# The second tile's w_in products ahead of the last turn, and the last two value runs side by side

**Trace summary.** The page is one execution under the profiler, slowest core; times in us unless marked ns, Lnnn a source line. Parts: engine busy times, 40 slices in busy tenths (PEclk is TensorE's granted clock), DMA queues, the critical chain, the costliest instruction groups (busy, mean ns, idle before and its releaser), DMA issues.

```text
span 733.3 us, 11027 instructions
## 1 busy us (share of the span) xinstructions
PE 727.1 (99%) x3784; PEld 578.4 (79%) x3784; DVE 555.2 (76%) x1013; ACT 472.1 (64%) x843; POOL 278.8 (38%) x248
## 2 busy tenths in 40 slices
PE   9999999999999999999999999999999999999997
PEld 4676777767777888888888888888888888888886
DVE  6887887878777888899888988976756646566555
ACT  6877787878767888776667777854353434435241
POOL 6544455545423544000000079449535516144210
PEclk9999999999999999999999999999999999999999
DMA  6555645543101333000000000001211102111103
GB/s 164 136 153 143 158 118 129 140 105 86 55 0 59 89 113 87 1 0 0 0 0 0 1 0 1 30 29 30 57 30 30 31 28 58 30 30 29 30 30 143
DMA packets 34929, 43.10 MB, mean 59 GB/s; under 512 B 4144, under 2 KB 23296, under 8 KB 34880
## 3 DMA queue, kind: packets, MB, share of 16 engines
q1 hardware_dynamic: 34560, 41.95, 21.2%
q10 hardware_dynamic: 320, 0.53, 0.3%
HBM read 26.61 MB, written 3.15 MB: 41 GB/s over the span
## 4 chain that ended last, share of the span: by engine, by line
PE 98%; DVE 1%; issue 0%; DVEq 0%
PE y_ps L1430 18%; PE t_ps L1323 9%; PE o_ps L1341 8%; PE y_ps L1469 6%; PE h_ps L1357 6%; PE y_ps L1470 6%; PE y_ps L1471 6%; PE h_ps L1359 6%; PE h_ps L1358 6%; PE s_ps L1309 5%; PE s_ps L1313 5%; PE r_ps L1443 3%; PE r_ps L1442 3%; PE r_ps L1441 3%; PE h_ps L1441 2%; PE h_ps L1443 2%
## 5 line engine op out<-in xcount | busy, mean ns | idle before, releaser
L1430 PE MATMUL y_ps<-g_hi,slot 128*128 128x512 f32 x384 | 126.3, 390 | 0.0
L566 POOL TENSOR_SCALAR probs<-probs,row_inv 128x768 f32<-128x768 f32 x96 | 87.7, 918 | 98.6 <-DVE row_inv L1030 98.1
L724 ACT ACTIVATE probs<-probs,least 128x768 f32<-128x768 f32 x96 | 89.9, 937 | 16.6 <-DVE probs L1025 15.9
L1025 DVE TENSOR_SCALAR_CACHE_REDUCE probs<-s_ps 128x768 f32<-128x768 f32 x96 | 91.7, 956 | 3.8 <-PE s_ps L1313 1.9
L1174 DVE TENSOR_TENSOR y_sum<-y_ps,y_sum 128x512 f32<-128x512 f32 x84 | 56.8, 686 | 36.7 <-PE y_ps L1471 36.7
L1430 PEld LDWEIGHTS y_ps<-g_hi,slot 128*128 128x128 f32 x384 | 72.1, 188 | 15.8 <-DVE g_lo L1134 0.7
L1323 PE MATMUL t_ps<-ident,probs 128*128 128x128 f32 x576 | 82.5, 278 | 0.1
L1357 PE MATMUL h_ps<-x_hi,slot 128*128 (+1 forms) x192 | 75.1, 391 | 0.0
L1430 PE MATMUL y_ps<-g_lo,slot 128*128 128x512 f32 x192 | 74.7, 389 | 0.0
L1358 PE MATMUL h_ps<-x_lo,slot 128*128 (+1 forms) x192 | 74.7, 389 | 0.0
L1359 PE MATMUL h_ps<-x_hi,slot 128*128 (+1 forms) x192 | 74.7, 389 | 0.0
(11 more groups left out here) (183 smaller groups left out, 1860.0 us busy)
## 6 DMA issues: line engine op xcount, KB each, us to landing
w_raw<-in_moe_w_in SPq DMA_DIRECT2D x32, 256.0 KB, 2.7
w_raw<-in_moe_w_out SPq DMA_DIRECT2D x32, 256.0 KB, 2.8
raw<-in_q SPq DMA_DIRECT2D x16, 192.0 KB, 3.2
v_nat<-in_v SPq DMA_DIRECT2D x16, 192.0 KB, 3.7
raw<-in_k SPq DMA_DIRECT2D x15, 192.0 KB, 3.5
k_main<-q_main SPq DMA_DIRECT2D x15, 192.0 KB, 2.6
k_cross<-q_main SPq DMA_DIRECT2D x15, 192.0 KB, 3.0
q_cross<-q_main SPq DMA_DIRECT2D x15, 192.0 KB
```

Source lines behind the costliest of these rows:

```text
L566: nc.gpsimd.tensor_scalar(probs[j % 4][:, :], probs[j % 4][:, :], row_inv[:, r:r + 1], 1.0, ALU.mult, ALU.mult).then_inc(normed, 1)
L724: nc.scalar.activation(probs[r][:, :], probs[r][:, :], ACT.Exp, scale=-1.0, bias=least[:, r:r + 1], accum_out=row_sum[:, r:r + 1]).then_in ...
L1025: nc.vector.tensor_scalar(probs[r][:, :], s_ps[j % 2][:, 0:SEQ], MASKED, None, ALU.min, ALU.min, accum_out=least[:, r:r + 1]).then_inc(cla ...
L1430: last = mm(y_ps[d][:, :], still, moving, start=(f == 0 and a == 0), stop=(f == FT - 1 and a == 2))
```

**Timings so far.**

- median of 3 runs: 735.54 us (735.2 to 736.23)
- the profiled execution, its time: 735.01 us
- its span in the trace: 733.3 us
- TensorE matmul busy: 727.1 us (99%)
- VectorE busy: 555.2 us (76%)
- ScalarE busy: 472.1 us (64%)
- GpSimd busy: 278.8 us (38%)
- granted TensorE clock: 1.00
- chain that ended last: PE 98%, DVE 1%

**Reference program.**

```python
mask = q_bucket[:, :, :, None] == k_bucket[:, :, None, :]
scores = np.where(mask, scale * np.matmul(q, k.transpose(0, 1, 3, 2)), -1000000000.0)
attn = np.exp(scores - np.max(scores, axis=-1, keepdims=True))
attn = attn / (np.sum(attn, axis=-1, keepdims=True) + 1e-09)
x = np.matmul(attn, v)                  # then heads side by side: 1536 x 512

h = x @ w_in                            # first MLP: 512 -> 2048
P = a[0] + a[1] * h + a[2] * h * h + a[3] * h * h * h
Q = 1.0 + np.abs(b[0]) * np.abs(h) + np.abs(b[1]) * h * h
x = (P / (Q + 1e-06)) @ w_out           # 2048 -> 512

h = x @ w_in2                           # second MLP
out = (h * np.clip(h + 3.0, 0.0, 6.0) / 6.0) @ w_out2
```

**Patch.** In TensorE's order, the second MLP tile's products (`hidden(1, 0, 0, 1)`) move from behind the turn of the last tile (`NTILE - 1` = 95) to ahead of it, and the first value run of the last pair (`weigh(PAIRS - 1, 0, ...)`) moves from ahead of this turn to behind it, next to the second value run. ScalarE reads the second tile ahead of its copy of tile 95, and splits the first value run's result behind the second tile's seed. VectorE makes the second tile's denominator ahead of its copy of tile 95 and its numerator and division behind it, and takes the value run's low part only after these. No work is added or taken away.

```diff
@@ ScalarE
             read_h(0, 0, 0)
             take_turned(NTILE - 2)
             seed(0, 0)
-            upper_x(2 * PAIRS - 2)
+            read_h(0, 1, 1)
             take_turned(NTILE - 1)
             upper_g(0, 0, 0)
-            read_h(0, 1, 1)
             seed(1, 1)
+            upper_x(2 * PAIRS - 2)
             upper_x(2 * PAIRS - 1)
@@ VectorE
             numerator(0, 0)
             take_turned(NTILE - 2)
             divide(0, 0)
+            denominator(1, 1)
             take_turned(NTILE - 1)
+            numerator(1, 1)
+            lower_g(0, 0, 0)
+            divide(1, 1)
             lower_x(2 * PAIRS - 2)
             dve.wait_ge(pt_act_made, NTILE)
             dve.wait_ge(x_ready, 2 * PAIRS - 1)
             dve.sem_inc(y_free, 3)
-            lower_g(0, 0, 0)
-            denominator(1, 1)
-            numerator(1, 1)
             lower_x(2 * PAIRS - 1)
             dve.wait_ge(x_ready, 2 * PAIRS)
             dve.sem_inc(y_free, 1)
-            divide(1, 1)
@@ TensorE
             hidden(0, 0, 0, 0, (KT - 1,))
             turn_probs(NTILE - 2)
+            hidden(1, 0, 0, 1)
+            turn_probs(NTILE - 1)
             weigh(PAIRS - 1, 0, tuple(range(TILES)))
-            turn_probs(NTILE - 1)
-            hidden(1, 0, 0, 1)
             weigh(PAIRS - 1, 1, tuple(range(TILES)))
```

**Effect.** Change in run time: +0.18%.

The changed kernel takes 736.83 us (median of 22 runs, 735.51 to 739.1), the kernel before 735.33 us beside it (22 runs, 734.67 to 736.6). The ratio is 1.0018, with a 95% interval of 1.0011 to 1.0025: slower by 1.3 us, between 0.8 and 1.8. The ratio is not that of the medians, which lie 1.50 us apart. The lowest times differ by 0.84 us. Of the 22 times of the changed kernel five lie above the highest of the kernel before (736.6) by more than 1 us: 737.97, 737.98, 738.96, 739.06 and 739.1. The last three have a mean granted clock of 0.997, 0.998 and 0.998, the other nineteen of 0.999 or 1.000.

A forecast was written before the change was run, and what follows sets the result against it. The prediction took TensorE, busy without a gap where the change acts, to bound the kernel. It added 0.8 us, from a 0.86 us stall in the turn of tile 95, to 735.54: 736.3 us, range 735.4 to 737.2.

The forecast's parts named there:

- the switch between kinds of work: Turn of tile 95 on TensorE: 0.81 us behind the value run, 0.66 behind w_in products; saves some 0.1 us at best.
- The value run of 4.02 us covered VectorE's copy: Before tile 95's turn: w_in products (2.74 us) replace the 4.02 us run, so TensorE comes before VectorE's copy ends at 216.93.
- The stall is 0.86 us: Second half of tile 95's turn waits from 216.07 to 216.93; third tile's products start at 225.35 against 224.58, 0.8 us later.
- Nothing gives it back: Behind the third tile's first products, work runs back to back as before; nobody waited for the second tile's earlier division.
- The copy of tile 95 stays in time for the second value run: VectorE's copy of tile 95 is done at 220.35, the second value run would start at 221.3: holds by 1 us.
- The way to a slower kernel through this copy: Tile 95's copy slips behind ScalarE's late read; second value run stalls 1 us too: about 737.4 us; chance of slower 0.11.
- A difference within 0.2%: Whole kernel: forecast 736.3 us, 735.54 plus 0.8; chance 0.85, against faster 0.04 and slower 0.11.

**Why the prediction was right.**

The forecast was 736.3 us, 0.8 over the kernel before; measured were 736.83 us against 735.33, a ratio of 1.0018 (1.0011 to 1.0025). The main cause is the one that was forecast: TensorE now comes to the second half of the last turn, that of tile 95, before VectorE has emptied its bank, and waits 0.93 us for VectorE's copy of tile 94. The stretch from the first tile's products to the third's, both of the first MLP, grew from 15.85 to 16.69 us in the profile, by 0.84 us. With this copy alone moved ahead of the first tile's numerator, the wait was gone, the stretch took 15.79 us, and the kernel 734.82 us against 735.11 (0.9993, 0.9983 to 1.0002).

The steps of the forecast in bold, each with what the runs showed:

- **TensorE has no gap here, so a reorder can save only the switch between kinds of work, some 0.1 us.** Right in kind, and too low by half. The forecast counted the turn, which took 0.81 us behind a value run and takes 0.66 behind products. The second value run saves as much again, 3.87 us behind another value run for 4.02 behind products. So the ceiling was about 0.3 us. With the early copy the stretch was only 0.06 us shorter than before, because the second value run took 4.09 us there: it started 0.25 us behind the end of VectorE's copy of tile 95, which is a likely cause and not a shown one.
- **The value run of 4.02 us covered VectorE's copy; products of 2.74 us do not.** Right. TensorE's turn of tile 95 started at 216.38 and half of it waited until VectorE's copy ended at 217.74. In the old order, the same earlier copy changed nothing: 735.53 us against 735.11 (1.0001, 0.9991 to 1.0011), stretch 15.85 us. So the copy's place matters only with the new order of TensorE's work.
- **The stall is 0.86 us and the third tile's products come 0.8 us later.** The wait was 0.93 and 0.89 us in two profiles, the loss 0.84 and 0.86 us. That the loss comes so near to the forecast is partly luck, as two errors cancel. Measured from its first transpose to the value run behind it, the turn takes 1.96 us (216.38 to 218.34), and 0.82 with the early copy (216.57 to 217.39): the stall costs 1.14 us, where the forecast's own times give 0.9, as the second half took 0.60 us from the end of the copy and not some 0.37. Against that stand 0.30 us saved, 0.15 in the turn and 0.15 in the second value run, where the forecast had the first alone: 1.14 - 0.30 = 0.84.
- **Nothing gives it back.** Right: from the third tile's first product to TensorE's last it takes 504.56 us before and 504.46 after.
- **The copy of tile 95 stays in time for the second value run, by 1 us.** Right, 1.2 us. The way to a slower kernel through this copy did not come.
- **A difference within 0.2%.** It held narrowly. The measured 1.3 us (0.8 to 1.8; 1.50 between the medians) is above the 0.84 that the stretch shows. The remaining 0.5 us are no fixed cost of the change: the kernel with the early copy has all of it but the wait and loses nothing. Two things are on record for them. The first is a spread ahead of the stretch, where nothing was changed. Six profiles of five kernels, all with the same work up to there, begin the stretch at 208.39, 208.41, 208.63, 208.66, 209.47 and 209.65 us, and one and the same kernel at 208.41 and 209.47; the two late ones are the two in which TensorE waits near the start for a transfer into `q_main` (0.77 and 1.07 us). The second is three of the 22 runs of the changed kernel, at 738.96 to 739.1 us with a mean granted clock of 0.997 to 0.998. Without them its mean lies 1.1 us above that of the kernel before, with them 1.4. Whether the clock fell behind the short wait in these three stays open, as no trace of them is at hand; one of 29 runs of the kernel before, which has no such wait, took 738.46 us at 0.998 as well, and none of 12 further runs of the changed kernel did. Run again beside other runs of the kernel before, the changed kernel was 0.78 us slower (1.0009, 0.9999 to 1.0019). So the 0.5 us are most likely spread, and a small further cost that comes with the wait is not excluded. What the forecast lacked is this term: it took the kernel before at 735.54 us and added the stall, with no word on a spread of 1.3 us in when attention ends.

A larger dose has the same cause and something on top. With VectorE's copy moved behind the first tile's division, TensorE waited 3.13 us, and the kernel took 739.53 us (1.0051, 1.0032 to 1.0069). The stretch lost 3.61 us more than with the short wait, of which 2.20 are wait and 1.35 are TensorE at a granted clock of 0.50.

**What to carry to other kernels.**

Where one engine is busy without a gap, a reorder of its own work can save only the switch between kinds of work, and what it risks is read from the other engines: for each piece that is moved, ask which buffer the next piece needs emptied, by whom, behind what else in that engine's written order, and whether the work now in between is longer than that (here 3.93 us passed from the end of one turn to the end of the copy, of which the first half of the next turn fills 0.33: 3.6 us were needed, the products have 2.7, and the value run of 4.0 had been enough). If such a reorder is wanted, move the release of the buffer with it: one copy ahead of one numerator took the loss away. The Trainium skill ("Perfetto Trace Analysis", section "Optimization Strategies") advises, when the matmul engine waits for others, to optimise the engines that block it; the kernel with the early copy agrees (stretch 15.79 us, not 16.69), and here only the order of VectorE's work had to change, not its amount.

**What the hardware showed that was not expected.**

A wait of TensorE of 0.93 us left the granted clock at 1.00 in every stretch around it. Windows of TensorE in the changed kernel (stretch us, its length, busy us and instructions, granted clock, DMA):

```profile
216.00:217.00 1.00, 0.87 (x6) 1.00 0.00 0
217.00:218.00 1.00, 0.20 (x2) 1.00 0.00 0
218.00:219.00 1.00, 1.00 (x9) 1.00 0.00 0
```

A wait of 3.13 us in the same place, with VectorE's copy behind the division, took the clock from 1.00 (2.4 GHz) to 0.50 (1.2 GHz) while TensorE stood still, and it came back at about 222 us, some 2.8 us after work had begun again at 219.2. That cost 1.35 us beside the wait itself: half a turn took 0.90 us for 0.55, and the value run behind it 5.02 for 4.02. The Trainium skill ("TensorE: Matmul & The Clock Gate", section "What's actually happening") states that a gate sets the clock to one of these two levels by how busy the engine has lately been; this trace agrees, with 0.50 and 1.00 and nothing lasting between. Of six executions of that kernel one took 737.96 us, the others 739.43 us and more; 737.96 is 2.4 us over the lowest of the changed kernel (735.53), about what the longer wait alone would cost. Its mean granted clock is 1.000, where four of the other five have 0.995 to 0.998, but one of 739.55 us has 1.000 too, and no trace of it is at hand, so whether the clock held there stays open.
